# The v and u products of a gated block, taken over three groups of 512 tokens instead of two batches of 768

### What does this kernel compute?

```python
def _moe2_ref(x, w_in, g_ln, w_sg, b_sg, w_out):
    h = x @ w_in                              # (2, 768, 1024)
    h = gelu_tanh(h)                          # written out in the reference
    u, v = h[..., :512], h[..., 512:]
    mu = np.mean(v, axis=-1, keepdims=True)
    var = np.mean((v - mu) ** 2, axis=-1, keepdims=True)
    v_n = (v - mu) / np.sqrt(var + 1e-06) * g_ln
    v_s = np.einsum('ts,bsd->btd', w_sg, v_n) + b_sg[None, :, None]
    gated = u * v_s
    return x + gated @ w_out

x = retention(q, k, v)                        # stage 1
x = token_and_channel_mix(x)                  # stage 2, ends with u + relu(u @ w_ch)
out = _moe2_ref(x, ...)                       # stage 3
```

### What does the change do?

`in_v` and `in_u` run by groups of 512 tokens (2, 1, 0), as `ch` does: six phases instead of four, each with four banks of 512 columns (`in_v` in banks 0 to 3, `in_u` in banks 4 to 7). Ring tiles are 128x512 instead of 128x768. Statistics, centring and the order of the semaphore counts go by groups; the norm factors and the scaling still go by batch, those of batch 1 after the second group and those of batch 0 after the third. On GpSimd the norm factors of batch 1 move behind the sums and low parts of the first six gate operands. On ScalarE the biases of banks 0 to 3 are seeded after the last `in_v`, the others during the last `in_u`.

```diff
--- before.py
+++ after.py
@@ -348,7 +348,7 @@
                 return [(x[:, m, cols], (dve_evac, p.evac0 + m + 1)) for m in range(DT)]
             if name == "in_v":
                 p = next(p for p in phases if p.name == "ch" and p.b == b)
-                return [(x[:, m, cols], (dve_evac, p.evac0 + m + 1)) for m in range(DT)]
+                return [(x[:, m, group(b)], (dve_evac, p.evac0 + m + 1)) for m in range(DT)]
             cols = group(b)
             return [(ug[:, m, cols], (gated, (3 if cols.stop > S else 2) * DT + m + 1)) for m in range(DT)]
 
@@ -386,12 +386,15 @@
             for m in range(DT):
                 x_added[b, m, half] = p.evac0 + m + 1
         MIXES = len(phases)
-        GROUPS = T // BANK
+        GROUPS, PER = T // BANK, BANK // P
         for g in reversed(range(GROUPS)):
             add_phase("ch", g, tiles_of("ch", g), DT, "dve", (GROUPS - 1 - g) % 2 * DT)
-        for b in ORDER:
-            add_phase("in_v", b, tiles_of("in_v", b), CHUNKS, "act")
-            add_phase("in_u", b, None, 2 * DT, "act")
+        for g in reversed(range(GROUPS)):
+            add_phase("in_v", g, tiles_of("in_v", g), PER, "act")
+            add_phase("in_u", g, None, DT, "act", PER)
+
+        def place_in_time(i):
+            return (GROUPS - 1 - i // PER) * PER + i % PER
 
         def vblock(k, second, column):
             return vg[:, ORDER[column] * CHUNKS + second * THIRD + k, :]
@@ -661,9 +664,9 @@
                         still, cols = (wout_hi[:, k, f], wout_lo[:, k, f]), t.stop - t.start
                         move = hi[:, t], lo[:, t]
                     else:
-                        f, t = slice(m * P, (m + 1) * P), slice(half * HALF, (half + 1) * HALF)
-                        still = win_hi[0][:, k, f], win_lo[0][:, k, f]
-                        move, cols = (hi[:, t], lo[:, t]), HALF
+                        f = slice(n * P, (n + 1) * P)
+                        still, cols = (win_hi[0][:, k, f], win_lo[0][:, k, f]), BANK
+                        move = hi[:, 0:BANK], lo[:, 0:BANK]
                     for j, (a, w) in enumerate(((0, 0), (0, 1), (1, 0))):
                         mm = pe.matmul(banks[p.bank0 + n][:, 0:cols], still[a], move[w],
                                        start=(k == 0 and j == 0 and (p.name not in ("tok", "sg") or p.fresh)),
@@ -674,7 +677,7 @@
                     pe.wait_ge(split_lo, p.tile0 + k + 1)
                     if p.name in ("tok", "sg"):
                         pe.wait_ge(aop_ready, p.job0 + (k // 2 if p.product == 4 else k) + 1)
-                    elif p.b == {"mix": 0, "ch": GROUPS - 1, "out": 0}.get(p.name, ORDER[0]):
+                    elif p.b == {"mix": 0, "out": 0}.get(p.name, GROUPS - 1):
                         pe.wait_ge(w_ready, first[p.name] + k + 1)
 
                 def wait_bank(n):
@@ -855,7 +858,7 @@
                 act.wait_ge(rstd_ready, o + 1)
                 for n in range(CHUNKS):
                     i = b * CHUNKS + n
-                    act.wait_ge(centred, o * CHUNKS + n + 1)
+                    act.wait_ge(centred, place_in_time(i) + 1)
                     act.activation(vg[:, i, :], vg[:, i, :], ACT.Copy, scale=rstd[:, i:i + 1]).then_inc(scaled, 1)
 
             def seed(p, n):
@@ -864,7 +867,7 @@
                     act.wait_ge(late_in, 16)
                 if n == DT:
                     act.wait_ge(shift_ready, 1)
-                act.wait_ge(act_evac, p.evac0 + n + 1)
+                act.wait_ge(act_evac, p.evac0 + n - p.bank0 + 1)
                 src = bias[:, HALF:S] if n < DT else shift[:, :]
                 act.activation(banks[n][:, 0:HALF], src, ACT.Copy).then_inc(seeded, 1)
 
@@ -919,11 +922,11 @@
                           or r >= mix_over and n_split < first["out"]):
                         split_weight(n_split)
                         n_split += 1
-                    if p.name == "in_u" and r == p.tile0 + p.k:
-                        scale(p.b)
+                    if p.name == "in_u" and r == p.tile0 + p.k and p.b <= 1:
+                        scale(ORDER[1 - p.b])
                     r += 1
                 assert n_split >= first["out"] or p.name != "in_u"
-                if p.name == "in_v" and p.b == ORDER[0]:
+                if p.name == "in_v" and p.b == GROUPS - 1:
                     for n in range(n_split, len(weights)):
                         split_weight(n)
                     n_split = len(weights)
@@ -934,20 +937,22 @@
                             act.activation(acc(p.product, n), banks[p.bank0 + n][:, 0:HALF], ACT.Copy).then_inc(act_evac, 1)
                             continue
                         if p.name == "in_v":
-                            dst, src = vg[:, p.b * CHUNKS + n, :], banks[n][:, :]
+                            dst, src = vg[:, p.b * PER + n, :], banks[n][:, :]
                         else:
-                            t0 = p.b * S + n % 2 * HALF
-                            dst, src = ug[:, n // 2, t0:t0 + HALF], banks[n][:, 0:HALF]
+                            dst, src = ug[:, n, group(p.b)], banks[p.bank0 + n][:, :]
                         act.activation(dst, src, ACT.Gelu_apprx_tanh).then_inc(act_evac, 1)
-                        if p.name == "in_u" and p.b == ORDER[0] and n % 2 and n // 2 < THIRD:
-                            operand(SG + S2S1 + n // 2)
-                        if p.name == "in_u" and p.b == ORDER[1] and n >= 1:
-                            seed(p, n - 1)
-                    if p.name == "in_v" and p.b == ORDER[0]:
+                        if p.name == "in_u" and p.b == GROUPS - 1 and n < THIRD:
+                            operand(SG + S2S1 + n)
+                        if p.name == "in_u" and p.b == 0 and n >= 1:
+                            seed(p, PER + n - 1)
+                    if p.name == "in_v" and p.b == GROUPS - 1:
                         for c in range(THIRD):
                             operand(SG + A11A12 + c)
-                    if p.name == "in_u" and p.b == ORDER[1]:
-                        seed(p, p.n_banks - 1)
+                    if p.name == "in_v" and p.b == 0:
+                        for n in range(PER):
+                            seed(p, n)
+                    if p.name == "in_u" and p.b == 0:
+                        seed(p, PER + DT - 1)
 
 
         @block.vector
@@ -1158,7 +1163,7 @@
                         xs = x[:, m, t]
                     elif p.name == "ch":
                         xs = x[:, n, group(p.b)]
-                    else:
+                    elif p.name in ("mix", "tok"):
                         xs = x[:, m, t0:t0 + HALF]
                     if p.by == "dve":
                         dve.wait_ge(bank_full, p.full0 + n + 1)
@@ -1170,10 +1175,10 @@
                     elif p.name == "ch":
                         dve.scalar_tensor_tensor(xs, banks[p.bank0 + n][:, :], 0.0, xs, ALU.max, ALU.add).then_inc(dve_evac, 1)
                     elif p.name == "in_v":
-                        i = p.b * CHUNKS + n
+                        i = p.b * PER + n
                         dve.wait_ge(act_evac, p.evac0 + n + 1)
                         dve.bn_stats(stats[:, i, :], vg[:, i, :]).then_inc(stats_ready, 1)
-                        dve.wait_ge(stats_ready, ORDER.index(p.b) * CHUNKS + n + 1)
+                        dve.wait_ge(stats_ready, place_in_time(i) + 1)
                         dve.bn_aggr(mv[:, i, :], stats[:, i, :]).then_inc(aggr_ready, 1)
                     elif p.name == "sg" and p.step is not KEEP:
                         us = ug[:, n, p.b * S + p.half * HALF:p.b * S + (p.half + 1) * HALF]
@@ -1196,9 +1201,9 @@
                         dve.tensor_tensor(xs, banks[p.bank0 + n][:, 0:t.stop - t.start], xs, ALU.add).then_inc(dve_evac, 1)
                 if p.name == "in_v":
                     dve.wait_ge(grow_in, 16)
-                    for n in range(CHUNKS):
-                        i = p.b * CHUNKS + n
-                        dve.wait_ge(aggr_ready, ORDER.index(p.b) * CHUNKS + n + 1)
+                    for n in range(PER):
+                        i = p.b * PER + n
+                        dve.wait_ge(aggr_ready, place_in_time(i) + 1)
                         dve.scalar_tensor_tensor(vg[:, i, :], vg[:, i, :], mv[:, i, 0:1], grow[:, :],
                                                  ALU.subtract, ALU.mult).then_inc(centred, 1)
 
@@ -1276,7 +1281,7 @@
             def norm_factors(b):
                 s = slice(b * CHUNKS, (b + 1) * CHUNKS)
                 b = ORDER.index(b)
-                pool.wait_ge(aggr_ready, (b + 1) * CHUNKS)
+                pool.wait_ge(aggr_ready, (b + 2) * PER)
                 pool.tensor_scalar(veps[:, s], mv[:, s, 1], EPS, None, ALU.add).then_inc(eps_ready, 1)
                 pool.wait_ge(eps_ready, b + 1)
                 if b == 0:
@@ -1314,13 +1319,13 @@
             pool.tensor_tensor(shift[:, :], bias[:, 0:HALF], bias[:, HALF:S], ALU.subtract).then_inc(shift_ready, 1)
```

(2 more changed lines are left out.)

### What does the profiler show before the change?

How to read it: one execution, slowest core, us unless ns; L and a number is a source line. 1 busy time by engine, 2 the same in 40 slices (tenths; PEclk the granted TensorE clock), 3 DMA queues, 4 the chain that set the end, 5 groups by cost and what they waited for, 6 DMA issues and landing times.

```text
span 353.0 us, 6394 instructions
## 1 busy us (share of the span) xinstructions
PE 347.9 (99%) x2512; PEld 315.9 (89%) x2512; DVE 250.8 (71%) x352; ACT 156.0 (44%) x266; POOL 152.1 (43%) x114
## 2 busy tenths in 40 slices
PE   8999999999999999999999999999999999999997
PEld 6788878879999999999988888998899999998885
DVE  3868787876498887999649542890587399985433
ACT  1555836677522312463335342755319837222200
POOL 3224562426888860574048032498960037000000
DMA  7975546501491300121164105043530000000233
GB/s 259 382 261 169 193 141 217 213 2 34 139 342 46 114 0 1 41 80 32 25 199 150 30 8 172 0 133 79 170 89 2 0 2 22 1 2 24 95 121 119
DMA packets 19041, 36.24 MB, mean 103 GB/s; under 512 B 2242, under 2 KB 5570, under 8 KB 19012
## 3 DMA queue, kind: packets, MB, share of 16 engines
q1 hardware_dynamic: 18864, 35.79, 31.0%
q10 hardware_dynamic: 148, 0.04, 0.1%
HBM read 32.68 MB, written 3.15 MB: 101 GB/s over the span
## 4 chain that ended last, share of the span: by engine, by line
PE 88%; DVE 6%; issue 3%; ACT 1%; DVEq 0%; ACTq 0%
PE bank L668 59%; PE ypair L668 18%; PE bank L632 5%; DVE am L1001 2%; PE ypair L606 2%; PE bank L724 1%; DVE x L991 1%; PE bank L565 1%; PE bank L619 1%; DVE xl L984 1%; DVE frac L1080 1%; PE bank L581 1%; PE ypair L596 1%; ACT sin L798 1%; DVE wtheta_lo L974 1%
## 5 line engine op out<-in xcount | busy, mean ns | idle before, releaser
L668 PE MATMUL bank<-wtok,ring 128*128 128x384 f32 x216 | 39.3, 334 | 0.0
L668 PEld LDWEIGHTS bank<-wtok,ring 128*128 128x128 f32 x216 | 37.6, 188 | 0.2
L1019 DVE TENSOR_TENSOR ring<-x,ring 128x512 fp32r<-128x512 f32 (+1 forms) x20 | 24.7, 1263 | 17.0 <-ACT ring L817 16.7
L668 PE MATMUL bank<-sgop,ring 128*128 128x384 f32 x198 | 35.8, 335 | 0.0
L668 PE MATMUL bank<-aop,ring 128*128 128x384 f32 x198 | 35.4, 334 | 0.0
L1019 DVE TENSOR_TENSOR ring<-zr,ring 128x512 fp32r<-128x512 f32 x24 | 30.4, 1296 | 7.0 <-ACT ring L817 6.8
L668 PEld LDWEIGHTS bank<-sgop,ring 128*128 128x128 f32 x198 | 34.4, 188 | 0.5 <-DVE ring L1019 0.4
L668 PEld LDWEIGHTS bank<-aop,ring 128*128 128x128 f32 x198 | 34.4, 188 | 0.0
L1250 POOL TENSOR_TENSOR sgop<-stage,sgop 128x768 fp32r<-128x768 f32 (+1 forms) x11 | 22.8, 2102 | 24.6 <-ACT sgop L850 24.6
L1238 POOL TENSOR_TENSOR zr<-xn,cos 128x512 f32<-128x512 f32 x12 | 16.0, 1336 | 34.9 <-ACT cos L807 34.9
L668 PE MATMUL bank<-ring,wch_hi 128*128 128x512 f32 x80 | 24.7, 389 | 0.0
(11 more groups left out here) (159 smaller groups left out, 836.5 us busy)
## 6 DMA issues: line engine op xcount, KB each, us to landing
stage<-in_w_sgT SPq DMA_DIRECT2D x9, 384.0 KB, 3.1
q_in<-in_qT SPq DMA_DIRECT2D x12, 256.0 KB, 3.5
kT_in<-in_kT SPq DMA_DIRECT2D x12, 256.0 KB, 4.3
k_in<-in_k SPq DMA_DIRECT2D x12, 256.0 KB, 4.4
v_in<-in_v SPq DMA_DIRECT2D x12, 256.0 KB, 2.7
outT<-x SPq DMA_DIRECT2D x11, 256.0 KB, 2.0
stage<-in_w_tok_rT SPq DMA_DIRECT2D x6, 384.0 KB, 5.2
stage<-in_w_sgT SPq DMA_DIRECT2D x12, 192.0 KB, 2.4
```

The lines of the kernel that those rows point to most:

```text
L668: mm = pe.matmul(banks[p.bank0 + n][:, 0:cols], still[a], move[w], start=(k == 0 and j == 0 and (p.name not in ("tok", "sg") or p.fresh)), ...
L1019: dve.tensor_tensor(ring[:, r % RING, 1, 0:n], src, ring[:, r % RING, 0, 0:n], ALU.subtract).then_inc(split_lo, 1)
```

### How fast was the old version?

| | |
|---|---|
| time, median of 3 runs | 354.73 us (354.40 to 355.04) |
| the profiled execution: its time, its span | 354.71 us, 353.0 us |
| PE busy | 347.9 us (99% of the span) |
| PE weight loads busy | 315.9 us (89%) |
| VectorE busy | 250.8 us (71%) |
| ScalarE busy | 156.0 us (44%) |
| GpSimd busy | 152.1 us (43%) |
| granted clock of TensorE | 1.00 over the span |
| PE busy in the stretch 206.9 to 273.1 us (`in_v` and `in_u`, both batches) | 66.2 of 66.2 us |

### What was expected?

TensorE was taken to bound the stretch from the first `in_v` to the gate: 354.7 us, less 0.6 for cheaper matmuls, plus 3.0 for a new stall, gives 357.1 us. Predicted: 357.0 us, range 355.4 to 358.5 us.

### What happened to the run time?

The edit cost 1.8% of the run time.

The changed kernel took 360.73 us (median of 5 runs, 360.35 to 361.25), the kernel before 354.72 us (354.40 to 355.04): 6.0 us slower, a ratio of 1.0177 with a 95% interval of 1.0166 to 1.0188. The forecast was 357.0 us, with 358.5 us as the upper end.

A forecast was written before the change was run, and what follows sets the result against it.

The forecast's parts named there:

- The cheaper matmuls: In `in_u`, 144 matmuls of 512 columns replace 192 of 384: 33.3 to 32.6 us, a gain of 0.6 us.
- The place of the stall: At the second group's `in_v`, its fourth ring tile comes late, behind the first `in_u`'s evacuations and three operands on ScalarE.
- The size of the stall: TensorE stands about 3 us for the second group's fourth ring tile, and nothing later gives them back.
- VectorE's low part of the tile: Last step before TensorE can use the fourth tile: from the split near 236.3 us to near 237.3 us.
- The sums: GpSimd's sums for the gate operands follow its low parts, from 226 us, the last pair behind a transfer, ending near 234.2.
- its need: TensorE ends `in_u` at 228.9 us and needs the fourth tile after two of four tiles, at 234.3 us.

### Why was the prediction right in its direction and wrong in its size?

The main cause of the measured 6.0 us: the ring tile that the second group's `in_v` needs half way was written by ScalarE only after gate operands that waited for GpSimd's sums. TensorE stood 4.1 us for it, and its matmuls then ran 3.5 us at half the clock. With these three operands moved in ScalarE's list from between the gelus of the first `in_u` to between those of the next `in_v` (they ran 5 to 8 us later for it), and nothing else, the kernel took 354.64 us, against 360.73 us with the change as it was and 354.86 us for the kernel before.

**The cheaper matmuls, forecast -0.6 us: right.** Matmuls of 512 columns start 227 ns apart, those of 384 173 ns apart, so 144 wide ones cost 0.6 us less than 192 narrow ones. With both waits removed by two moves in the lists, the kernel took 353.93 us, 0.9 us under the kernel before (ratio 0.9976, interval 0.9964 to 0.9989); 0.2 us of this the kernel before had lost between its matmuls.

**The place of the stall: right.** The forecast followed the fourth tile back through the last gelu, the last operand, the sums and the transfer, and the chain of waits after has just these steps. Its reason was right too: a phase of four banks gives TensorE 5.4 us of work before it asks for the tile, the one of six banks gave 8.2 us, which had been just enough.

**The size of the stall, forecast 3.0 us: it was 4.1 us.** The step that failed here is the last one, VectorE's low part of the tile, taken as 1.0 us (from 236.3 to 237.3 us): it took 2.1 us. The row before showed 1.96 us for a tile half as large again; with GpSimd idle the same instruction takes 0.69 us, and with GpSimd at work three times that. Held back behind it, GpSimd's own low parts left it at 0.69 us and the stall at 2.6 us. The sums ended 1.0 us later than forecast (235.2 us): they began 0.3 us later, and took 8.9 us with the transfer where 8.2 had been allowed; four of them took 1.34 to 1.46 us beside a busy VectorE, the last two 1.0 without it. TensorE came 1.1 us later than forecast to its need, which cancels that. The Trainium skill, in "SBUF — State Buffer", section "Who interferes with whom", says that a VectorE instruction with two SBUF inputs contends with a GpSimd instruction that reads SBUF, and that such contention is an exclusive lock. The trace agrees: VectorE's instruction started at 237.20 us, 0.2 us into one of GpSimd's that lasted to 238.8, and ended at 239.3, 0.5 us after that one's end; GpSimd's next one took 2.27 instead of 1.81 us.

**A wait at the group's first tile, not forecast: 0.5 us.** The forecast looked at ScalarE's list for this tile and not at VectorE's, where four centrings stood in front. The four took 8.28 us beside GpSimd's low parts, 2.07 us each, where one takes 0.73 us undisturbed. Centring behind the ring tiles instead made the kernel 0.7 us faster (354.64 to 353.93 us).

**What the stall does to the clock, not forecast: 1.7 us.** The forecast charged the stall with its own length alone. The 8 matmuls behind it lay 0.43 us apart, at a granted clock of 0.51 to 0.54. Filled with 16 useless matmuls, the same stall left the clock at 1.00 and the kernel took 358.93 us, 1.8 us less. The Trainium skill, in "TensorE: Matmul & The Clock Gate", section "Part 1: The HAM clock gate", says that this gate gives one of two levels, 1.2 or 2.4 GHz, by how busy the engine has been of late; that agrees with the two spacings, 0.43 and 0.227 us. This missing term is the largest error of the forecast: with 1.1 us more for the stall, 0.5 us for the first tile and 1.7 us for the clock, the forecast sum of 357.1 us becomes 360.4 us. The 0.3 us left to 360.7 are about what the profiled execution had lost before the stage began (0.4 us).

### What carries over to other kernels?

When phases are cut smaller, the work that TensorE has in hand between asking for one tile and the next shrinks, while fixed lists on the other engines don't: for each tile, look at what stands before it in the in-order list of every engine that writes it, and whether one of those entries waits for a third engine. Move such entries to where nothing is urgent; here one line of order was worth 6.1 us and the tiling itself 0.6 us. Price a stall of TensorE that is microseconds long with the matmuls behind it at half the clock as well, and price a two-input VectorE instruction beside a busy GpSimd at about its own length plus what is left of the GpSimd instruction that it meets (here 0.69 us became 2.10 us).

### What did the runs show of the hardware that was not expected?

- TensorE's clock fell to its lower level in all five timed executions of the changed kernel (mean clock 0.990 to 0.995); in the profiled one it fell behind a stall of 4.1 us. With GpSimd's low parts held back, where the stall was 2.6 us in the one profiled execution and the clock stayed at 1.00, the mean clock was 0.995 in the other three of four: the same program took 357.29 us in the one and 358.6 to 359.3 us in the others. What decides between them no run here shows. The Trainium skill, in "TensorE: Matmul & The Clock Gate", section "Part 1: The HAM clock gate", says that the chip looks at activity in windows that run freely and don't start anew with the kernel, which would fit.
- The same 128x512 subtraction on VectorE took 0.69 us with GpSimd idle and 2.10 us beside it; a centring took 0.73 us alone and up to 2.36 us beside it. GpSimd itself lost much less: its three low parts took 5.46 us when VectorE did only its statistics (one input each) beside them, and 6.36 us beside the centrings. The statistics, too, kept their 0.69 us beside GpSimd.
